# Splitting 16 instead of ten pieces of the MLP's weights before the MLP starts

### Which function is being tuned?

```python
# q, k, v: (4, 8, 576, 64); window 128
scores = np.where(mask, scale * q @ k.T + bias, -1e9)      # mask: 0 <= rel < 128
attn = softmax(scores) @ v
x = attn.transpose(0, 2, 1, 3).reshape(2304, 512)
h = x @ w_in                                               # 512 -> 2048
x = (np.maximum(h, 0) + alpha * np.minimum(h, 0)) @ w_out  # 2048 -> 512
logits = x @ w_gate                                        # 8 experts, 288 tokens each
assigned = greedy_by_logit(logits, cap=288)
out[mask_e] = np.maximum(x[mask_e] @ w1[e], 0) @ w2[e]     # 512 -> 1024 -> 512
```

### What was edited?

The number of pieces that are split in the stretch where the first attention steps run alone goes from 10 to 16. In that stretch a piece then follows every one and a half halves, not every 2.4. With two pieces per tile of chunk 0 as before, the splits end with tile 7 and not with tile 10. No instruction is added or taken away; the pieces, their order and the buffers stay.

```diff
 LEAD, LANDING = 20, 16
 WARM, KEEP_WARM = 10, 2
 NE = 3
-W_LEAD = 10
+W_LEAD = 16
 RING = 2 * CHUNK
```

### What does the profiler show before the change?

One profiled execution on the slowest core, in us unless ns is written; L12 is line 12 of the kernel. 1 busy time (PEld: TensorE's weight loads), 2 busy tenths in 40 slices (PEclk: granted clock), 3 DMA queues, 4 the chain that ended last, 5 costly groups with the idle time before them and its releaser, 6 DMA issues.

```text
span 916.0 us, 18575 instructions
## 1 busy us (share of the span) xinstructions
PE 850.5 (93%) x6801; PEld 770.5 (84%) x6801; DVE 501.2 (55%) x1733; ACT 413.9 (45%) x1178; POOL 433.5 (47%) x442
## 2 busy tenths in 40 slices
PE   3788999999999999999999999967989999999995
PEld 2677888889898989888898998954978888999994
DVE  4856657666566566666665642346776766311111
ACT  5866555455444444554544422113343434555531
POOL 5588433323333233333233222204858687899741
PEclk9999999999999999999999999976999999999998
DMA  6344111111110101111110001005435454555501
GB/s 197 120 143 140 36 58 35 35 42 35 41 36 18 58 19 35 59 36 36 41 36 24 1 2 40 1 24 186 161 124 181 126 177 141 182 191 201 164 27 34
DMA packets 35497, 74.31 MB, mean 81 GB/s; under 512 B 4816, under 2 KB 5072, under 8 KB 35408
## 3 DMA queue, kind: packets, MB, share of 16 engines
q1 hardware_dynamic: 31088, 62.76, 21.1%
q0 software_dynamic: 3072, 9.44, 3.2%
q10 hardware_dynamic: 1248, 0.93, 0.3%
HBM read 63.68 MB, written 9.44 MB: 80 GB/s over the span
## 4 chain that ended last, share of the span: by engine, by line
PE 80%; DVE 11%; issue 2%; ACT 2%; POOL 2%; DMA 1%; ACTq 0%; SPq 0%; DVEq 0%; POOLq 0%
PE bank L591 20%; PE bank L578 20%; PE bank L706 10%; PE bank L723 9%; PE bank L557 6%; PE bank L546 4%; PE bank L533 3%; PE bank L630 3%; DVE reach L972 2%; PE bank L606 1%; PE bank L687 1%; DVE hot L1020 1%; DVE prob L898 1%; DMA w_raw<-moe_w_out 1%; DVE prob L886 1%
## 5 line engine op out<-in xcount | busy, mean ns | idle before, releaser
L1084 POOL TENSOR_TENSOR h_lo<-hid,h_hi 128x256 fp32r<-128x256 f32 x144 | 106.3, 738 | 317.0 <-ACT h_hi L781 316.9
L781 ACT ACTIVATE h_hi<-hid 128x256 fp32r<-128x256 f32 x144 | 60.0, 417 | 262.5 <-PE bank L591 251.9
L1056 POOL TENSOR_TENSOR w_lo<-ew_stage,w_hi 128x512 fp32r<-128x512 f32 x126 | 158.5, 1287 | 23.1 <-ACT w_hi L818 22.6
L919 DVE TENSOR_SCALAR hid<-bank,alpha 128x256 f32<-128x256 f32 x144 | 69.4, 482 | 148.1 <-PE bank L578 145.9
L591 PE MATMUL bank<-wo_hi,h_hi 128*128 128x512 f32 x288 | 114.2, 397 | 0.0
L591 PE MATMUL bank<-wo_hi,h_lo 128*128 128x512 f32 x288 | 113.5, 394 | 0.0
L591 PE MATMUL bank<-wo_lo,h_hi 128*128 128x512 f32 x288 | 112.7, 391 | 0.0
L578 PE MATMUL bank<-x_hi,wi_hi 128*128 128x256 f32 x576 | 94.7, 287 | 0.0
L578 PE MATMUL bank<-x_hi,wi_lo 128*128 128x256 f32 x576 | 92.7, 283 | 0.0
L578 PE MATMUL bank<-x_lo,wi_hi 128*128 128x256 f32 x576 | 92.7, 283 | 0.0
L578 PEld LDWEIGHTS bank<-x_hi,wi_hi 128*128 128x128 f32 x576 | 84.9, 190 | 7.9
(11 more groups left out here) (146 smaller groups left out, 1945.5 us busy)
## 6 DMA issues: line engine op xcount, KB each, us to landing
ew_stage<-moe_w SPq DMA_DIRECT2D x64, 512.0 KB, 3.7
raw<-qkv SPq DMA_DIRECT2D x40, 384.0 KB, 3.0
y_rows<-w_raw SPq DMA_DIRECT2D x18, 256.0 KB, 2.0
w_raw<-moe_w_in SPq DMA_DIRECT2D x16, 256.0 KB, 3.3
w_raw<-moe_w_out SPq DMA_DIRECT2D x16, 256.0 KB, 2.8
bias<-c_bias ACTq DMA_DIRECT2D x1, 768.0 KB, 6.2
xg<-y_rows,tok_idx POOLq DMA_INDIRECT x24
result<-o_row,tok_idx POOLq DMA_INDIRECT x24, 4.0
```

The lines of the kernel that those rows point to most:

```text
L781: s.activation(h_hi[:, n % 2, :], hid[:, n % 2, :], ACT.Copy).then_inc(h_hi_done, 1)
L919: step(v.tensor_scalar(hid[:, k, :], h, 0.0, alpha[:, f:f + 1], ALU.min, ALU.mult))
L1056: eng.tensor_sub(half_of(w1_lo, w2_lo, n, h), ew_stage[:, n % NSTAGE, h * D:(h + 1) * D], half_of(w1_hi, w2_hi, n, h)).then_inc(signal, 1)
L1084: g.tensor_sub(h_lo[:, n % 2, :], hid[:, n % 2, :], h_hi[:, n % 2, :]).then_inc(h_lo_done, 1)
```

### What were the times without the change?

| what | value |
|---|---|
| time, median of 3 runs | 920.79 us (918.49 to 921.63) |
| the profiled execution's own time | 918.47 us |
| its span | 916.0 us |
| TensorE matmul busy | 850.5 us (93%) |
| VectorE / ScalarE / GpSimd busy | 501.2 / 413.9 / 433.5 us |
| mean granted clock of TensorE | 0.976 |

### Did it help?

Change in run time: +0.55%.

The kernel became slower: 925.07 us, median of 16 runs (918.16 to 928.51), against 918.71 us for the kernel before in 16 runs too (916.13 to 925.84). The ratio is 1.0055, 95% interval 1.0034 to 1.0077: 5.1 us of 918.71, between 3.1 and 7.1. The profiled execution took 921.83 us, its span 920.0 us.

A forecast was written before the change was run, and what follows sets the result against it. Attention's chain through TensorE, ScalarE and VectorE bounds the first stretch, then GpSimd fills up in the MLP's first chunk. About 2 us won against 2.5 us lost gave +0.5 us: 921.3 us, range 917.8 to 924.8.

The forecast's parts named there:

- likeliest case: Whole kernel: time stays within 0.3% of the kernel before, no measurable change; chance 0.61.
- The gain: MLP's first chunk: three tiles, 8 to 10, freed of splits win about 3 x 0.65 = 2 us.
- the cost: Attention stretch: six more pieces fit GpSimd's idle time, but their ScalarE copies lengthen the chain by perhaps 2.5 us.
- everything behind is one chain: Behind the change: both the 2 us gain and the 2.5 us cost reach the kernel's end, giving +0.5 us.
- 7.7 us on GpSimd fits its idle time.: Attention stretch: six pieces at 1.29 us each on GpSimd, 7.7 us, fit in its idle time.
- A piece may come late: Attention stretch: with three staging buffers a piece may come late from its transfer; no size given.
- 6 x 0.63 = 3.8 us on ScalarE lengthens the chain by 2.5 us.: Attention stretch: six copies on ScalarE, already 80 to 85% busy, lengthen the chain by perhaps two thirds of 3.8 us.
- the rival named on the faster side: ScalarE's waits absorb six copies, tiles 8 to 10 clear GpSimd's backlog: 917.5 us; chance of over 0.3% faster 0.15.

### Why was the prediction wrong on its likeliest case?

The forecast was no measurable change: 2 us won in the MLP's first chunk against 2.5 us lost in the attention stretch, +0.5 us, which gave 921.3 us with a range of 917.8 to 924.8. Measured were 925.07 us, just above that range, and +5.1 us (3.1 to 7.1) against the kernel before, slower by 0.55%. The gain was read well; the cost was mis-sized, 4.86 us instead of 2.5 us in the attention stretch and 7.55 us by tile 7, and its main carriers were not the one that was named.

**The gain: right, a little small.** Tiles 8 to 10 freed of splits were to win about 2 us. From the low part of tile 7 to that of tile 12 the kernel before took 18.95 us and the changed one 15.89 us: 3.06 us. All measured kernels with 16 pieces took 15.89 to 15.93 us there, all with ten 18.58 to 18.95 us. That everything behind is one chain held too: of 4.49 us at tile 12, 4.42 us were left at the MLP's last tile.

**The cost: 2.5 us forecast, 7.55 us measured.** The attention stretch ended 4.86 us later (first up product at 51.67 instead of 46.81 us), and by tile 7 the delay had grown to 7.55 us. Three steps of the prediction failed:

1. *"7.7 us on GpSimd fits its idle time."* It fits there, but it isn't free: the VectorE instructions of a tensor with a scalar in attention's normalisation, the addition and the scaling, end only when GpSimd's running subtraction does. An addition to two columns that takes 0.17 us took 1.24 us, until a subtraction of 1.27 us that had begun 0.07 us before it was over. In the stretch these instructions took 12.6 us before and 17.0 us after. With six more subtractions on GpSimd alone, which nothing reads, they took 16.0 us, the stretch ended 3.48 us later, and the kernel was 0.27% slower (0.05 to 0.50%). The Trainium skill (SBUF — State Buffer, Who interferes with whom) says that such instructions can use ports which VectorE shares with GpSimd, that whichever starts first keeps them for its whole length, and that the form that also writes out an accumulator stays clear of this. The runs agree: in that form the addition took 0.15 us with ten pieces and with 16. But this hold is not the whole loss: in that form 16 pieces still ended the stretch 4.07 us behind ten (47.02 and 42.95 us).

2. *"A piece may come late" was named and not priced.* At one piece for every one and a half halves, the fourth piece is wanted at 12.07 us, while its buffer, one of three, was refilled from 10.96 us on; ScalarE stood 2.55 us, with attention's copies behind it. With a fourth buffer for the first pieces the stretch ended at 49.44 instead of 51.67 us, and with the normalisation in its accumulator form at 43.73 instead of 47.02 us, 3.29 of the 4.07 us.

3. *"6 x 0.63 = 3.8 us on ScalarE lengthens the chain by 2.5 us."* As a cause of its own this is the smallest. With the accumulator form and the fourth buffer, so with neither hold nor late fourth piece, 16 pieces ended the stretch 0.78 us behind ten (43.73 and 42.95 us), all six copies and subtractions included. Six more copies alone did cost 2.58 us, the size forecast, but 2.2 us of normalisation came with them. So the rival named on the faster side, that ScalarE's waits absorb the copies, was nearly right on the copies and missed for the first two reasons.

By these differences the 4.86 us can be split in two ways. With the late piece taken out first, it is 2.2 us (51.67 to 49.44), longer holds are 1.9 us, and 0.8 us is what the six pieces cost without either. With the hold taken out first, it is 0.8 us, the late piece 3.3 us, and the rest again 0.8 us. So the two overlap. Each figure is a difference of single traces; GpSimd alone gave 3.5 us and ScalarE alone 2.6 us, which add up to more than the whole.

**What the sum had no term for: TensorE's clock.** From the first up product to tile 7 another 2.7 us were lost, 2.1 us of them up to the third up product (8.74 us behind the first before, 10.88 us after). The granted clock stood at half, 1.2 GHz, from about 42 us in both kernels and came back while TensorE was at the first two up products, at about 49 us before and 55.5 us after; the two took 4.0 us before and 4.7 us after. After the change it fell again at about 59 us, behind an idle time of TensorE of 2.36 us; before, 2.41 us idle at the same place were followed by no fall. The same two microseconds, before and after (granted clock: third figure from the end):

```profile
60.00:62.00 2.00, 1.91 (x10) 1.17 (x8) 1.97 (x5) 1.98 (x5) 1.80 (x3) 1.00 0.45 132
```

```profile
60.00:62.00 2.00, 2.00 (x15) 1.78 (x14) 0.04 (x1) 1.60 (x5) 2.00 (x3) 0.50 0.58 189
```

In that second spell, from the transposes of the probabilities to the third up product, TensorE took 3.81 us (58.74 to 62.55 us) where it had taken 2.31 us (53.24 to 55.55 us). The mean granted clock over the runs was 0.968 after (16 runs) and 0.971 before (31 runs); if TensorE had work all the while, that would be some 2.8 us, an estimate from these means and 918.71 us. How much of the 5.1 us is the clock's was not settled: its low spells differ from run to run, and the 2.2 us that the fourth buffer had won were lost again in tiles that ran at a lower clock.

In the same stretch a second piece comes late: right behind the first up product ScalarE stood 3.96 us for the 18th piece, and the low part of tile 0 came 6.67 us behind that product and not 4.17 us. VectorE stood 0.90 us for ScalarE there, but TensorE's idle time did not grow. No run took this wait away, so its share is open.

**The main cause of the outcome**: the six pieces in the attention stretch are not six cheap copies in idle time. They make ScalarE wait for a buffer and VectorE's normalisation wait for GpSimd, delay the MLP's start by 4.86 us, and with the late clock 7.55 us by tile 7; the freed tiles give back only 3.06 us. With hold and late fourth piece both taken out, 16 pieces are level with ten: 0.11 us behind them at tile 12 and at the MLP's last tile, where the changed kernel stood 4.49 and 4.42 us behind the kernel before. With the hold alone taken out the kernel with 16 pieces took 920.52 us, no more than the kernel before (ratio 1.0009, 0.9985 to 1.0033), but that gain is not the change's: ten pieces in the same form took 916.75 us, 3.8 us less. With the late piece taken out as well, 16 pieces took 918.66 us, so in no run did they beat ten.

Why 1.9 us are left between those two is answered only in part. Their two profiled executions are 3.0 us apart at the end and 0.11 us at the MLP's last tile (594.74 and 594.63 us), so the difference arises behind the MLP, where the change does nothing. In the eight traces that part took 316.9 to 317.2 us in the four whose granted clock stayed at 1.00 from 660 to 760 us, the kernel before and the changed one among them, and 319.1 to 321.2 us in the four whose clock fell there. Whether some kernels meet this fall more often than others stays open.

### What carries over to other kernels?

Idle time of GpSimd is not free time when VectorE sits on the chain: look for VectorE instructions of one form whose mean time is far above their shortest (here 488 ns against 160 ns), since such a hold is shown as busy time and in no list of waits. Before moving staged work into a tighter schedule, write down when each buffer comes free; here the fourth of 16 pieces already came too late. And price a delay at the start of a matmul stretch together with the clock: here the first two up products took 4.7 us instead of 4.0 us because more of them ran at half clock, and a second low spell cost another 1.5 us.

### What did the runs show of the hardware that was not expected?

- An instruction on two columns was held as long as a large one: 1.24 us instead of 0.17 us. The reciprocal right behind it on the same tile was never held (166 ns before and after).
- The form with an accumulator is slower by itself (128x256: 477 ns and 83 ns for reading the accumulator, where the old form took 0.62 us for two) and still made the kernel with ten pieces 0.40% faster (0.19 to 0.61%), because it isn't held.
- The granted clock of a row can lack its beginning. It is 1.00 in the rows from 0 to 40 us, but until 35.3 us (38.2 us after the change) the matmuls of the value product mostly took 0.41 us, as at granted 0.50, and then 0.28 us. The first entry of the granted clock in the two traces lies at about these times, 35.4 and 38.4 us, and a stretch without an entry is shown as 1.00; so the attention stretch ran at half clock to there, and the durations of the matmuls decide.
- Behind the MLP, where all eight kernels run the same code, an execution took 316.9 to 317.2 us or 319.1 to 321.2 us, according to whether the granted clock fell there between 660 and 760 us.
